# VectorE's order within a step of windowed attention: maxima, reciprocals, scaling, copy

## The diff under test

VectorE's four groups of work within a step are put in another order. The instructions, their operands and their semaphores stay.

```diff
             for i in range(STEPS + 1):
-                if 0 <= i - 3 < CELLS:
-                    dve_x(ve, i - 3)
                 if i < CELLS:
                     dve_maximum(ve, i)
                 if 0 <= i - 1 < CELLS:
                     dve_recip(ve, i - 1)
+                if 0 <= i - 3 < CELLS:
+                    dve_x(ve, i - 3)
+                if 0 <= i - 1 < CELLS:
                     dve_pT(ve, i - 1)
```

## The computation

```python
scores = scale * np.matmul(q, k.transpose(0, 1, 3, 2))
...
scores = np.where(keep, scores + bias, -1000000000.0)
scores = scores - np.max(scores, axis=-1, keepdims=True)
a = np.exp(scores)
a = a / (np.sum(a, axis=-1, keepdims=True) + 1e-09)
x = np.matmul(a, v)
...
k = np.maximum(xk @ w_k, 0.0)
v = k * k @ w_v
r = 1.0 / (1.0 + np.exp(-(xr @ w_r)))
y = r * v
...
out = y + np.maximum(layer_norm(y) @ w_ch1, 0.0) @ w_ch2
```

## Baseline

| | |
|---|---|
| median of three runs | 562.44 us |
| the profiled execution | 561.04 us, its span 559.2 us |
| TensorE matmuls busy | 529.4 us (95%) |
| ScalarE busy | 262.6 us (47%) |
| VectorE busy | 224.5 us (40%) |
| GpSimd busy | 205.3 us (37%) |
| chain that ended last | PE 82%, ACT 9%, issue 4%, DVE 3% |
| granted TensorE clock | 1.00 of full speed in every stretch asked for |

### One profiled run, no edit

How to read it: one execution, slowest core, us unless ns; L and a number is a source line. 1 busy time by engine, 2 the same in 40 slices (tenths; PEclk the granted TensorE clock), 3 DMA queues, 4 the chain that set the end, 5 groups by cost and what they waited for, 6 DMA issues and landing times.

```text
span 559.2 us, 7642 instructions
## 1 busy us (share of the span) xinstructions
PE 529.4 (95%) x2760; PEld 427.4 (76%) x2760; DVE 224.5 (40%) x551; ACT 262.6 (47%) x518; POOL 205.3 (37%) x138
## 2 busy tenths in 40 slices
PE   3999777799999999999999999999999999999997
PEld 2777665688887888888888878888888888888885
DVE  5866566564388403310026872232333103321002
ACT  3677777576467544532125775444324122443210
POOL 1211111435353353444444433433434443353431
PEclk9999999999999999999999999999999999999999
DMA  5355432133322322323234223223232234323211
GB/s 170 112 185 177 159 112 89 34 106 89 112 77 77 112 76 81 108 80 108 87 102 167 98 76 100 89 76 112 76 113 76 92 96 164 100 75 114 75 39 75
DMA packets 51735, 56.85 MB, mean 102 GB/s; under 512 B 4081, under 2 KB 40945, under 8 KB 51697
## 3 DMA queue, kind: packets, MB, share of 16 engines
q1 hardware_dynamic: 48096, 53.19, 30.5%
q10 hardware_dynamic: 3600, 3.16, 1.7%
HBM read 53.19 MB, written 3.15 MB: 101 GB/s over the span
## 4 chain that ended last, share of the span: by engine, by line
PE 82%; ACT 9%; issue 4%; DVE 3%; ACTq 0%; DVEq 0%
PE bank L525 14%; PE bank L580 8%; PE bank L512 8%; PE bank L514 8%; PE bank L579 8%; PE bank L583 8%; ACT probs L627 6%; PE bank L517 6%; PE bank L519 6%; PE bank L541 4%; PE bank L544 4%; PE bank L540 4%; PE bank L479 2%; ACT pT L634 2%; PE bank L562 1%
## 5 line engine op out<-in xcount | busy, mean ns | idle before, releaser
L412 POOL TENSOR_TENSOR wlo<-raw,whi 128x1024 fp32r<-128x1024 f32 x78 | 188.4, 2416 | 252.2 <-PE bank L525 143.0
L646 ACT ACTIVATE whi<-raw 128x1024 fp32r<-128x1024 f32 x78 | 82.3, 1056 | 90.3 <-PE bank L583 90.3
L844 DVE SCALAR_TENSOR_TENSOR up_lo<-bank,up_hi 128x512 fp32r<-128x512 f32 x48 | 33.2, 692 | 109.3 <-ACT up_hi L694 109.3
L512 PE MATMUL bank<-z_hi,whi 128*128 128x512 f32 x192 | 75.9, 396 | 0.0
L580 PE MATMUL bank<-whi,up_lo 128*128 128x512 f32 x192 | 75.8, 395 | 0.0
L579 PE MATMUL bank<-whi,up_hi 128*128 128x512 f32 x192 | 75.7, 394 | 0.0
L514 PE MATMUL bank<-z_lo,whi 128*128 128x512 f32 x192 | 75.7, 394 | 0.0
L583 PE MATMUL bank<-wlo,up_hi 128*128 128x512 f32 x192 | 75.6, 394 | 0.0
L694 ACT ACTIVATE up_hi<-bank 128x512 fp32r<-128x512 f32 x48 | 28.6, 597 | 75.1 <-PE bank L525 75.1
L627 ACT ACTIVATE probs<-probs,ntop 128x232 f32<-128x232 f32 x96 | 45.7, 477 | 28.9 <-DVE ntop L786 28.9
L517 PE MATMUL bank<-up_lo,whi 128*128 128x512 f32 x144 | 57.0, 396 | 0.9 <-DVE x_f L853 0.9
(11 more groups left out here) (96 smaller groups left out, 748.4 us busy)
## 6 DMA issues: line engine op xcount, KB each, us to landing
raw<-in_moe_w_ch SPq DMA_DIRECT2D x48, 512.0 KB, 3.5
qk_cell<-in_qk_cells SPq DMA_DIRECT2D x24, 308.0 KB, 3.3
raw<-in_moe_w_k SPq DMA_DIRECT2D x12, 512.0 KB, 3.4
raw<-in_moe_w_v SPq DMA_DIRECT2D x12, 512.0 KB, 3.8
v_cell<-in_v_cells SPq DMA_DIRECT2D x24, 192.0 KB, 2.4
raw<-in_moe_w_r SPq DMA_DIRECT2D x6, 512.0 KB, 3.6
out<-x_tok ACTq DMA_DIRECT2D x12, 256.0 KB, 2.4
counts_i<-in_n_global ACTq DMA_DIRECT2D x1, 1.0 KB, 4.3
```

The lines of the kernel that those rows point to most:

```text
L412: po.tensor_tensor(wlo[u % 2][:, :], raw[u % NW][:, :], whi[u % NW].bitcast(F32), ALU.subtract).then_inc(w_lo, 1)
L512: pe.matmul(o, hi[:, a], z_hi[:, c, :], start=c == 0, stop=False, skip_group_check=True)
L646: ac.activation(whi[u % NW], raw[u % NW][:, :], ACT.Copy).then_inc(w_hi, 1)
L844: ve.scalar_tensor_tensor(up_lo[:, tile, :], g_bank(use), 0.0, up_hi[:, tile, :].bitcast(F32), ALU.max, ALU.subtract).then_inc(up_lo_done, 1)
```

## Timing with the edit

Faster: a run takes 1.7% less time than it did.

The changed kernel takes 552.55 us, the median of four runs (551.56 to 553.69), against 562.20 us for the kernel before (561.43 to 562.48, four runs): 9.65 us less, a ratio of 0.9831, 95% interval 0.9807 to 0.9856. Two of the four runs had a mean granted TensorE clock of 1.000 and took 551.56 and 551.89 us, two had 0.997 and took 553.21 and 553.69 us. The profiled execution took 551.56 us, its span 549.6 us (559.2 before).

The account below looks back on a forecast made before the run. Attention was taken as bound by a ring of TensorE, ScalarE and VectorE, the MLP by TensorE. Gains of 2.2, 2.7 and 2.7 us gave 562.4 - 7.6 = 554.8 us, between 552.5 and 558.0 us.

Parts of the forecast that it names:

- The mechanism: Attention's TensorE, ScalarE, VectorE ring: maxima start ahead of the scaling of x, so ScalarE's exponentials lose a 0.91 us wait.
- Early steps: Seven plain attention steps, without table-filled steps 3 and 4, become TensorE bound: 0.32 us each, 2.2 us.
- Mixing steps: Eight steps where VectorE waits for ScalarE's mix or rounded copy: only the scaling's 0.34 us a step goes, 2.7 us.
- Weight steps: Three steps in which ScalarE converts weights: ScalarE becomes the bound and its wait goes, 0.91 us each, 2.7 us.
- The way to the other side: Transposes' copy, 0.42 us of scaling later, gates next weighted sums in 24 steps: about 10 us later, 572.5 us (slower: 0.03).
- The sum: Over the attention steps, 2.2, 2.7 and 2.7 us together 7.6 us, taking the kernel from 562.4 to 554.8 us.

## Afterwards

### Why the prediction was right in its direction, and what it mis-sized

The main cause of the gain: VectorE runs in program order, and the scaling of x stood ahead of four maxima that were ready and that ScalarE needed next. In the early steps and in those with a weight conversion the maxima no longer stand behind the scaling's wait (1.05 us in a steady early step, 2.23 us in a weight step) and its own 0.34 us; in the steps with mixing only the 0.34 us. With the maxima first, in an early step the first of them starts 0.83 us after the scores instead of 1.97 us, ScalarE's waits for maxima fall from 28.9 to 19.4 us in all, and the MLP, bound by TensorE, starts 9.66 us earlier and lasts as long as before (450.02 and 450.08 us). The kernel went from 562.20 to 552.55 us. By the Trainium skill, "PSUM — Partial Sum Buffer", section "Engine vs sequencer instructions", the queues of ScalarE, VectorE and GpSimd are strictly first in, first out; the trace agrees, as the first maximum started 0.34 us after the scaling had, whether that had waited 1.05 us, 2.23 us or not at all.

Point by point:

- **The mechanism.** It was forecast that the change takes ScalarE's wait for the first maximum out of a ring of three engines. That is what the runs show. With the old order kept, but the operation on x freed of its wait for ScalarE (x left unscaled), the kernel took 556.27 us against 561.96, and its steady early steps ran at 3.26 us as with the change.
- **Early steps (up to step 12, plain attention), forecast 2.2 us: mis-sized.** This is the step that failed. The prediction took seven steps at 0.32 us and left out steps 3 and 4 as filled with the building of tables. The traces show 0.42 us up to step 3's first exponential, 0.33 of them from the order, and 3.58 us over the nine steps behind it, 4.0 us together. Tables are built there, as it said (1.06 us of them put off the maximum of step 5), but the next step made that good, and the nine steps took 3.25 us each on average, as the steady ones did. A steady step gained 0.39 us, not 0.32: TensorE's idle time was 0.32 us, but without it the weighted sums also begin before the modelled end of the scores (0.99 us behind their start, with 1.05 us of busy time shown), so a step fell from 3.65 to 3.26 us. With the new order in steps 3 to 12 alone the kernel gained 4.5 us (3.7 to 5.6).
- **Mixing steps, forecast 2.7 us, measured 2.6.** In these eight steps ScalarE and VectorE also mix tokens for the MLP. VectorE waits for ScalarE's mix or rounded copy, and only the scaling's own time leaves the ring of these two: 4.56 to 4.22 us and 4.40 to 4.08 us. With the operation on x freed of its wait but kept in its place, these steps stayed at 4.56 and 4.40 us, which shows that here the place costs and not the wait.
- **Weight steps, forecast 2.7 us, measured 3.0.** In these three steps ScalarE also converts weights. It became the bound, as forecast. The period fell from 4.60 to 3.59 us, 1.0 us a step against the 0.91 us of idle time; without a wait ScalarE's rows overlap by 0.1 us (the exponential starts at 61.14 us, the copy ahead of it ends by its row at 61.24). With the new order from step 13 on alone the kernel gained 6.6 us (5.5 to 7.4).
- **The way to the other side**, a later copy of the transposes that gates the weighted sums, did not happen. In steady early steps and in weight steps the copy, behind the scaling, still waited 0.43 to 0.55 us for TensorE, as forecast. In mixing steps it did not, against the forecast: it came right behind the scaling, 0.31 us later for it. There the weighted sums waited 0.49 to 0.50 us for ScalarE's half of the copy, before and after, so the delay had room.
- **The sum.** 4.0 + 2.6 + 3.0 = 9.6 us where 7.6 had been forecast. Of the two more, 1.8 came from the early steps. The time of 552.55 us lies 0.05 us inside the lower edge of the stated range, and it does so by luck: the two runs with the granted clock at 1.000 took 551.56 and 551.89 us, below the range, and the two at 0.997 took 553.21 and 553.69 us. The kernel before took 561.04 and 561.19 us at 1.000 and 562.43 to 562.63 us at 0.997, so at one clock the gain is about 9 us (8.7 to 9.6).

After the change the first exponentials of steps 3 to 7 are unevenly spaced (3.19, 3.62, 2.65, 3.64 us). The trace shows a table of 1.06 us in front of the first maximum of step 5, which starts 1.48 us after its scores instead of 0.83; step 6 catches up, and the weighted sums of step 6 wait 0.22 us for ScalarE. No run without the tables was made, so that they cause all of it is not shown.

### What to carry to other kernels

In an engine's program order, put first the work that is ready and that another engine of the ring waits for. Put behind it what only drains results and itself waits. Price the exchange by the kind of step. Where the draining operation waits, its wait is gained too, until the next engine binds; where it does not wait, only its own time is. When idle time in front of a pipelined engine goes, compare start-to-start distances: the gain was 0.39 us for 0.32 us of idle time shown. Moving the scaling only behind the first of the four maxima was not enough: by the start of step 23 that kernel was 3.2 us behind the full change (556.43 us in all against 552.55, of which some is clock).

### What the runs showed of the hardware that was not expected

TensorE's first steps run slowly, and the clock explains it. Eight score matmuls take 1.92 us in steps 0 and 1 and 1.05 us from step 3 on, in all six traces. In step 2, behind the same work in the same order, they took 1.05 to 1.92 us. The clock column reads 1.00 there, but this is an empty record: the first entry in each trace's own list of clock entries, which says full clock, begins in or near step 2, and the column reads 1.00 where there is no entry. Set beside the scores of step 2, the start of this entry orders all six:

| kernel | scores of step 2 start, us | first clock entry starts, us | eight score matmuls, us |
|---|---|---|---|
| scaling behind the first maximum | 14.13 | 13.88 | 1.05 |
| new order from step 13 on | 14.29 | 14.60 | 1.18 |
| the changed kernel | 14.29 | 14.67 | 1.22 |
| the kernel before | 14.22 | 14.93 | 1.39 |
| scaling without its wait | 14.34 | 15.56 | 1.64 |
| new order to step 12 | 14.20 | 16.09 | 1.92 |

An estimate from these rows, with the pace of 1.92 us up to the entry and of 1.05 us behind it, gives 1.05, 1.19, 1.22, 1.37, 1.60 and 1.91 us. So the clock was at its lower level of 1.2 GHz until the entry begins and at 2.4 GHz from there. TensorE had been idle for 3.45 us ahead of the scores of step 1 and worked almost without a pause from there. By the Trainium skill, "TensorE: Matmul & The Clock Gate", section "What's actually happening", the clock is 1.2 GHz when TensorE has been idle and 2.4 GHz when busy; the traces agree, as the time of the same matmuls falls by a factor of 1.8 (1.92 to 1.05 us). In the two traces with the latest rise the last copy of step 2 starts at 18.07 and 18.21 us, against 17.60 in the changed kernel: 0.5 and 0.6 us, as much as some differences between variants of this kernel.

The second place is behind step 23, where TensorE waits 1.7 to 2.1 us for ScalarE. The trace of the kernel with the scaling behind the first maximum has the clock at half from there on, in the windows view:

```profile
99.21:102.62 3.41, 3.41 (x23) 3.08 (x24) 0.51 (x2) 0.47 (x2) 2.64 (x3) 0.50 0.00 0
```

The eight transposes of the probabilities that begin in this stretch took 1.81 us, against 1.09 in the kernel before. The trace with the scaling freed of its wait has the same stretch from 100.89 us on (transposes 1.87 us). The stretches cost 1.8 and 1.4 us. The four other traces have no such stretch, though TensorE waits there as well: 2.06 us in the kernel before, 1.73 us in the kernel after. Why the clock falls in some runs and not in others stays open. An estimate: 3.41 us at half the clock in a span of 555 us gives a mean of 0.997, the clock of the longer runs of the kernels before and after. That these runs had the same stretch is not shown, as their traces were not kept.
